# Routed experts: a copy moved to ScalarE, a running count as one reduction, and a weight block split by GpSimd

**Profile.** How to read it: one execution, slowest core, us unless ns; L and a number is a source line. 1 busy time by engine, 2 the same in 40 slices (tenths; PEclk the granted TensorE clock), 3 DMA queues, 4 the chain that set the end, 5 groups by cost and what they waited for, 6 DMA issues and landing times. The chain is left out here.

```text
span 792.5 us, 16723 instructions
## 1 busy us (share of the span) xinstructions
PE 706.8 (89%) x4883; PEld 624.0 (79%) x4883; DVE 548.3 (69%) x1666; ACT 308.9 (39%) x781; POOL 331.6 (42%) x476
## 2 busy tenths in 40 slices
PE   4999999997358898987989989998999999999996
PEld 2899999995137784857787878974988899899996
DVE  6898999986677687877888665473645366456552
ACT  3443343341035160422544545541534255345440
POOL 4788787783013140411532525451415044151451
PEclk9999999998559899999999999999999999999999
DMA  9877777733452520332333454254645244451610
GB/s 204 216 218 206 213 207 219 214 107 116 111 172 81 175 64 36 105 96 81 122 106 98 120 162 166 62 185 159 211 141 182 59 139 155 136 183 43 206 36 19
DMA packets 102232, 109.57 MB, mean 138 GB/s; under 512 B 39341, under 2 KB 87086, under 8 KB 102160
## 3 DMA queue, kind: packets, MB, share of 16 engines
q1 hardware_dynamic: 91840, 88.21, 38.4%
q0 software_dynamic: 4080, 12.61, 4.9%
q10 hardware_dynamic: 6240, 7.86, 3.1%
HBM read 89.45 MB, written 20.02 MB: 138 GB/s over the span
## 5 line engine op out<-in xcount | busy, mean ns | idle before, releaser
L639 POOL TENSOR_TENSOR parts_w2l<-all_w,parts_w2h 128x320 fp32r<-128x320 f32 x128 | 112.0, 900 | 278.0 <-ACT parts_w2h L626 277.7
L713 DVE SCALAR_TENSOR_TENSOR l_hl<-bank,l_hh 128x384 fp32r<-128x384 f32 (+1 forms) x138 | 78.0, 566 | 95.9 <-ACT l_hh L709 93.4
L709 ACT ACTIVATE l_hh<-bank 128x384 fp32r<-128x384 f32 (+1 forms) x138 | 68.9, 499 | 133.7 <-PE bank L680 123.7
L676 PE MATMUL bank<-l_xh,parts_w1h 128*128 128x384 f32 x256 | 90.6, 354 | 10.7 <-DVE l_hl L713 9.7
L677 PE MATMUL bank<-l_xl,parts_w1h 128*128 128x384 f32 x256 | 87.0, 340 | 0.0
L678 PE MATMUL bank<-l_xh,parts_w1l 128*128 128x384 f32 x256 | 86.9, 340 | 0.0
L633 DVE TENSOR_TENSOR parts_w1l<-all_w,parts_w1h 128x384 fp32r<-128x384 f32 x128 | 77.6, 638 | 1.0 <-ACT parts_w1h L619 0.6
L700 PE MATMUL bank<-parts_w2h,l_hh 128*128 128x320 f32 x232 | 74.4, 321 | 0.7 <-DVE l_hl L713 0.5
L1507 PE MATMUL bank<-parts_w2h,l_hh 128*128 128x320 f32 x192 | 68.9, 359 | 3.3 <-issue 1.7
L702 PE MATMUL bank<-parts_w2h,l_hl 128*128 128x320 f32 x232 | 71.6, 309 | 0.0
L701 PE MATMUL bank<-parts_w2l,l_hh 128*128 128x320 f32 x232 | 71.5, 308 | 0.0
(11 more groups left out here) (270 smaller groups left out, 1694.0 us busy)
## 6 DMA issues: line engine op xcount, KB each, us to landing
all_w<-in_moe_w SPq DMA_DIRECT2D x16, 1024.0 KB, 5.6
all_w<-in_moe_w SPq DMA_DIRECT2D x10, 1280.0 KB
all_w<-in_moe_w SPq DMA_DIRECT2D x32, 256.0 KB, 6.3
all_w<-in_moe_w ACTq DMA_DIRECT2D x6, 1280.0 KB
att_kT<-in_kT SPq DMA_DIRECT2D x24, 256.0 KB, 2.8
att_qD<-in_qT SPq DMA_DIRECT2D x48, 128.0 KB, 3.2
att_qT<-in_qT SPq DMA_DIRECT2D x24, 256.0 KB, 3.2
rows<-parts_pad SPq DMA_DIRECT2D x8, 483.0 KB, 7.0
```

The lines of the kernel that those rows point to most:

```text
L639: ops.tensor_tensor(sh.w2l[:, r, p, :], sh.w2[:, p, :], sh.w2h[:, r, p, :].bitcast(FP), ALU.subtract).then_inc(sh.w2_low, 1)
L676: T.matmul(dst, sh.w1h[:, r, k, f], xh[:, k, :], start=k == 0, stop=False)
L709: return nc.scalar.activation(hh, src, ACT.Relu)
L713: return nc.vector.scalar_tensor_tensor(hl, src, 0.0, hh.bitcast(FP), ALU.max, ALU.subtract)
```

**Old kernel.**

- time, median of 3 (lowest to highest): 794.95 us (794.02 to 799.89)
- profiled execution: time, span: 794.18 us, 792.5 us
- PE busy: 706.8 us, 89% of the span
- VectorE (DVE) busy: 548.3 us, 69%
- ScalarE (ACT) busy: 308.9 us, 39%
- GpSimd (POOL) busy: 331.6 us, 42%
- mean granted clock of the matrix engine: 0.955 of full speed

**Reference program.**

```python
def _moe_ref(x, w_gate, w1, w2):
    N, D = x.shape
    E = w_gate.shape[1]
    cap = N // E
    logits = x @ w_gate
    order = np.argsort(-logits.flatten())
    ...   # the best pairs first; a token is taken once, an expert takes cap tokens
    for e in range(E):
        mask = assigned == e
        h = np.maximum(x[mask] @ w1[e], 0.0)
        out[mask] = h @ w2[e]
    return out

def _moe2_ref(x, w_gate, w1, w2):
    logits = x @ w_gate
    expert_idx = np.argmax(logits, axis=1)
    ...   # probs = softmax(logits); gate_w = each row's probability of its expert
    for e in range(E):
        mask = expert_idx == e
        h = np.maximum(x[mask] @ w1[e], 0.0)
        out[mask] = gate_w[mask, None] * (h @ w2[e])
    return out
```

**Patch.** Three parts, all in `routed_layer`. The copy of the row numbers into column DM of the result rows leaves `gates` on VectorE; ScalarE does it after it has kept the first tile of the expert's result, with a semaphore (`tag_done`) that the scatter waits for. In `places`, the counts of choices seen so far, summed tile by tile with a drain between the additions, become one reduction over the tiles, and one addition that stands after the multiplication. In the five experts with routing, block 7 of the low half of the next w1 is split by GpSimd, after its low halves of w2, with a wait for the seven blocks before it, and no more by VectorE between the first row tile and `route`.

```diff
--- before.py
+++ after.py
@@ -770,7 +770,7 @@
         lg, eq2, ex = sb("lg", [P, CT, NE]), sb("eq2", [P, CT, NE]), sb("ex", [P, CT, NE])
         top, first, total = sb("top", [P, CT]), sb("first", [P, CT]), sb("total", [P, CT])
         choice2 = sb("choice2", [P, CT, NE], BF)
-        seen = sb("seen", [P, NE], BF)
+        seen, seen_now = (sb(x, [P, NE], BF) for x in ("seen", "seen_now"))
         pos, place = sb("pos", [P, CT, NE]), sb("place", [P, CT])
         place_i = sb("place_i", [P, 2, CT], mybir.dt.uint32)
         pad, counts_i = sh.pad, sh.counts
@@ -785,6 +785,7 @@
                             "flag_ready counts_ready tot_psum run_ready base_psum base_ready side_ready slot_psum rows_ready "
                             "order_ready".split())
         raw_in = [sem(f"raw_in{i}") for i in range(2)]
+        tag_done = sem("tag_done")
         (xT_psum, xh_done, xT_done, up_psum, hh_done, h_done, down_psum, y_done, yT_psum, yT_done,
          lgT_psum, lgT_done, lg_psum, lg_max, ex_done, choice_done, rank_psum, place_done, scattered, total_psum, padded, pe_carry) = (
             sem(n) for n in "xT_psum xh_done xT_done up_psum hh_done h_done down_psum y_done yT_psum yT_done "
@@ -843,6 +844,7 @@
 
             def scatter(e, tiles, step):
                 pool.wait_ge(place_done, step + 1)
+                pool.wait_ge(tag_done, e + 1)
                 if e == 0:
                     pool.wait_ge(padded, 16 * NE)
                 for j in tiles:
@@ -863,6 +865,10 @@
                     gather(e + 1)
                 if e:
                     low_w2(e, range(6, FT))
+                if routes(e):
+                    pool.wait_ge(sh.w1_low, FT * (e + 1) + 7)
+                    for p in range(7, FT):
+                        split_low_w1(nc, pool, nc.gpsimd, sh, e + 1, (e + 1) % 2, p)
             low_w2(NE, range(FT))
             scatter(NE - 2, range(CT), NE - 2)
             for j in range(CT):
@@ -904,6 +910,9 @@
                 if e >= 2 and j == 0:
                     act.wait_ge(scattered, 16 * CT * (e - 1))
                 nc.scalar.activation(y[:, e % 2, j, 0:DM], p_down[(CT * e + j) % 2][:, 0:DM], ACT.Copy).then_inc(y_done, 1)
+                if j == 0:
+                    act.wait_ge(rows_ready, e + 1)
+                    nc.scalar.activation(y[:, e % 2, :, DM], number[:, e, :], ACT.Copy).then_inc(tag_done, 1)
 
             def logits_copy(e):
                 act.wait_ge(lgT_psum, e + 1)
@@ -1155,7 +1164,6 @@
                 V.tensor_scalar(total[:, tiles], total[:, tiles], 1e-9, None, ALU.add)
                 d()
                 V.reciprocal(y[:, r, tiles, DM + 1], total[:, tiles])
-                V.tensor_copy(y[:, r, tiles, DM], number[:, e, tiles])
 
             def places(e, step, tiles, ranks):
 
@@ -1163,12 +1171,11 @@
                 dve.wait_ge(rank_psum, step + 1)
                 V.tensor_tensor(pos[:, tiles, :], ranks.rearrange("p (j e) -> p j e", e=NE),
                                 region[:, :].unsqueeze(1).to_broadcast([P, n, NE]), ALU.add)
-                for j in range(tiles.start, tiles.stop):
-                    if j > tiles.start:
-                        d()
-                    V.tensor_tensor(seen[:, :], seen[:, :], choice2[:, j, :], ALU.add)
+                with nc.allow_low_precision("counts up to CT are exact"):
+                    V.tensor_reduce(seen_now[:, :], choice2[:, tiles, :].rearrange("p j e -> p e j"), AX.X, ALU.add)
                 d()
                 V.tensor_tensor(pos[:, tiles, :], pos[:, tiles, :], choice2[:, tiles, :], ALU.mult)
+                V.tensor_tensor(seen[:, :], seen[:, :], seen_now[:, :], ALU.add)
                 d()
                 V.tensor_reduce(place[:, tiles], pos[:, tiles, :], AX.X, ALU.add)
                 d()
@@ -1264,8 +1271,6 @@
                     route(e - 1, slice(0, CT), p_s[:, CAP:CAP + CT * NE])
                 if e + 1 < NE:
                     row_tile(e + 1, 0)
-                if k:
-                    low_w1(e + 1, range(7, FT))
                 if k and e:
                     route(e - 1, slice(0, CT), p_s[:, CAP:CAP + CT * NE])
                 if e + 1 < NE:
```

**Outcome.** The kernel now needs 0.67% less time.

The kernel after the change took 790.67 us (median of 10 executions, 786.18 to 799.45) beside 794.12 us before (10 executions). The ratio is 0.9933, with a 95% interval from 0.9906 to 0.996: 5.3 us less, between 3.2 and 7.5. The profiled execution took 793.21 us, its span is 791.5 us.

What follows compares the result with a forecast made beforehand. The matrix engine sets the pace through the routed experts, stopping only where another engine is late. Of 6.6 us removable by copy and counting, 4.3 were taken, plus 0.5 for w1: 4.8 us, giving 790.0 us, range 786.0 to 794.5.

Steps and rivals of the forecast that it cites:

- the counting: In VectorE's backlog at an expert's start: one reduction replaces 1.16 us of running additions, about 0.9 us off each of six.
- the copy: Row-number copy leaving VectorE for each of eight experts: 0.36 us as profiled, less when queued; about 0.2 us counted.
- the w1 block: Five low blocks of w1 leave VectorE, 0.68 us each; it then mostly waits for row tiles, so 0.5 us altogether.
- stay within 1%: Whole kernel's time: chance 0.82 within 1%, 0.15 faster by over 1%, 0.03 slower by over 1%.
- the waits are uneven: Up products' waits for low hidden rows, 9.7 us in total, 1.2 us in some experts: 4.3 of 6.6 us taken.
- little of the freed time would be lost again: After the low-half waits shrink, up products are bound by the matrix engine, so little freed time is lost; no size given.

**Why the prediction was right in its total and wrong in its parts.**

In this part "at equal clock" means that kernels are compared at one mean granted clock of the matrix engine, 0.955, by a line fitted through their executions, since the clock differs from one execution to the next and the time with it. Experts are counted from 0.

**The main cause.** The kernel got about 4 us faster because less of VectorE's time stands ahead of the low hidden halves at the start of an expert. The wait of the up products for them fell from 9.7 us to 4.3. With the counting alone changed it fell to 5.2 us, with the copy alone to 8.1, with the w1 block alone only to 9.6. The forecast was 790.0 us, by 4.8 us less; the median came out at 790.67 us, and at equal clock the gain is 4.4 +- 0.8 us. That the change would stay within 1% was right (ratio 0.9933).

**How the forecast's sum is built.** It takes 0.9 us for the counting and 0.2 us for the copy off each of six experts: 5.4 and 1.2 us, which is its 6.6 us. Of these it keeps 4.3 us, because the waits are uneven, which in proportion is 3.5 us for the counting and 0.8 us for the copy. With 0.5 us for the w1 block that makes 4.8 us.

**A term that was mis-sized: the copy.** Of the 0.8 us forecast, the copy moved alone gained 1.8 +- 0.7 us. The row showed a mean of 357 ns, and the forecast argued that a copy behind others costs less. That mean mixes five copies of about 135 ns with five of 395 to 767 ns, which all began during a subtraction of GpSimd and ended 21 to 29 ns after it. With the copy left on VectorE but written as a reduction, all ten took 127 to 134 ns, and the wait for the low hidden halves fell to 8.0 us, as far as with the copy on ScalarE.

**A term that was mis-sized: the counting.** It was to free 5.4 us, 3.5 us of them kept, from 1.16 us of additions that one reduction would replace. It did take 4.5 us off the wait, but the time fell by only 1.7 +- 0.7 us. And the 1.16 us was mostly not work: the additions took 140, 700 and 170 ns, the middle one held to the end of GpSimd's subtraction. Three reductions in place of the three additions, with every drain kept, took 3.2 us off the same wait. So the larger part of what the counting took off this wait was the hold, not the number of instructions. In time that is not shown: the three reductions gained 0.5 +- 0.8 us, the single one 1.2 +- 1.0 us more.

**A term within the doubt: the w1 block.** 0.5 us was forecast, 1.0 +- 0.8 us measured, with the block alone. GpSimd took 1007 to 1018 ns for each, near the 1.1 us of the forecast, and the matrix engine never waited for one.

**The step that failed: that little of the freed time would be lost again.** The forecast's reason was that the up products are then bound by the matrix engine. They are, but the next engine then was late. The wait for GpSimd's low halves of w2 rose from 1.4 to 3.4 us. In expert 6 GpSimd sent three gathers, about 1 us each, ahead of its last two blocks, and the matrix engine now reached them too soon: 2.0 us in one wait in place of 0.3, while VectorE no longer cost 1.2 us there. With the gathers put behind the blocks that wait vanished and 2.2 +- 1.0 us more was gained at equal clock (787.61 us median), though waits of 1.4 and 1.1 us for the gathered rows then appeared in experts 5 and 6. The opposite test agrees: with about 0.8 us of plain work put back into the counting of each expert, the wait for the low hidden halves rose by 2.3 us, the wait for w2 fell by 2.0, and the time rose by 1.4 +- 1.1 us.

**A second return, which was not thought of.** The hold moved to other instructions. The casts that make the gather's list, before and after (least, median, most ns):

```profile
L1130 DVE CAST l_row_i<-l_number x8: 169/170/670, 224.9 to 482.2; 128x3 uint32<-128x3 f32 x8
```
```profile
L1139 DVE CAST l_row_i<-l_number x8: 169/324/1481, 226.3 to 480.3; 128x3 uint32<-128x3 f32 x8
```

Before, two of the eight were held, for 246 and 670 ns; after, five were, for 309 to 1481 ns against 169. With this cast and the cast of the places replaced by reductions, on top of the reordered gathers, the kernel gained 2.1 +- 1.0 us more, to 8.7 +- 0.8 us under the kernel before.

**Why the total was still right.** The counting came out 1.8 us below its share and the copy 1.0 and the block 0.5 us above theirs, so that they nearly cancelled. Seen by the waits, the 2.3 us that the forecast struck off for uneven waits were close to the 2.0 us that came back as a wait for w2, which it had put at almost nothing. That was luck.

**What to carry to other kernels.**

Before a row's duration goes into a sum, look at its single instructions: equal ones of 0.14, 0.70 and 0.17 us are one piece of work and one hold, and a hold is removed by another form of the instruction, as well as by moving it. Where GpSimd streams through SBUF, small VectorE steps with two SBUF inputs, copies and casts can be written as reductions, as ten copies that took 132 to 767 ns took 127 to 134. And when an engine is freed, look at once at what the matrix engine waits for next: here GpSimd's program order took 2.0 us back until three gathers were moved, and then the gathered rows themselves came 1.1 and 1.4 us late.

**What the runs showed of the hardware.**

A VectorE addition of 8 bf16 numbers in each partition took 145 to 166 ns, or 689 to 816 ns when a subtraction of GpSimd was running as it began, and then ended 12 to 21 ns after it; held too were f32 copies of three numbers (767 ns at most) and casts of three (up to 1481 ns, over the ends of two subtractions in a row). Small reductions that took the place of such instructions were never held: counting reductions 24 of 24, 21 of them beside a subtraction, and reductions for the copy 10 of 10, five of them beside one. Nor was the low half of the hidden rows, with one of its two inputs in PSUM, in 64 of 64 with 16 beside a subtraction. In one case, removing a hold early in a group of instructions left the next two-input instruction held: with the copy on ScalarE alone, the mean of the multiplication in the counting rose from 374 to 584 ns.
